# Delta-rule attention and two feed-forward stages: the second mixture's first units reordered, keys and queries turned by halves of the rows

## The diff under test

1. Keys and queries are turned by half the rows: 32 turns of 64 rows by 128 per set and tensor instead of 16 of 128 by 128. The first chunk's rows go to one PSUM bank, the second's to another; a gram product waits for the two copies of its chunk instead of all four.
2. In the last tile VectorE reads the logits in PSUM, not their copy. ScalarE's copy waits for that.
3. The ranks' matmuls stand one slice of the first unit's up earlier.
4. VectorE's order at the start of the second mixture: the low parts of h are split between and ahead of the parts of the table, both scalings by the gate come before `block_table`, the second unit's rows are split before it.
5. The second unit (blocks 2 and 3) takes the fullest expert's weights without the table, on every engine. The fullest expert counts at least two units. Its ids are loaded with an offset known early. The table has one column less.
6. The ids of blocks 4 and 5 are loaded once their offsets are known; the next expert's weights once blocks 4 and 5 are gathered, not 2 and 3. ScalarE and VectorE split the first expert's weights two or three slices sooner, with the pieces loaded sooner.

```diff
...
+FIRST_LOADS = {5: (0, 1), 6: (2, 3), 7: (4, 5), 8: (6,)}
...
-            def keys_t(t, m):
-                if m == 0:
+            def turned_rows(name, t, g):
+
+                to = [fill((name, t, 2 * g + c)) for c in range(2)]
+                for j in range(8):
+                    pair = 8 * g + j
+                    for c in range(2):
+                        mm = pe.transpose(to[c][0][:, CH * j:CH * j + CH],
+                                          kq_in_rows[half_p(c), 2 * pair:2 * pair + 2, :].rearrange("p a d -> p (a d)"),
+                                          ident[half_p(c), half_p(c)])
+                        if j == 7:
+                            mm.then_inc(to[c][1], 1)
+
+            def keys_t(t, g):
+                if g == 0:
                     pe.wait_ge(s.kq_in, 16 * (2 * t + 1))
-                b, done = fill(("KT", t, m))
-                for j in range(4):
-                    pair = 4 * m + j
-                    mm = pe.transpose(b[:, P * j:P * j + P], kq_in_rows[:, 2 * pair:2 * pair + 2, :].rearrange("p a d -> p (a d)"),
-                                      ident[:])
-                mm.then_inc(done, 1)
+                turned_rows("KT", t, g)
 
             def gram_k(t, c):
-                for m in range(4):
-                    pe.wait_ge(*is_drained(("KT", t, m)))
+                for g in range(2):
+                    pe.wait_ge(*is_drained(("KT", t, 2 * g + c)))
...
-                    if between is not None and f == 2:
+                    if between is not None and f == 1:
...
             block_t(Blk(0, 3))
+            pe_unit(Blk(0, 2), 1)
             pe.wait_ge(s.tab_rdy, 1)
 
             with pe.Fori(0, UNITS // 2 - 1) as i:
-                pe_unit(Blk(i, 2))
                 pe_unit(Blk(i, 4))
-            pe_unit(Blk(UNITS // 2 - 1, 2))
+                pe_unit(Blk(i, 6))
...
-                if n == TT - 1 and 5 <= f < 12:
+                if n == TT - 1 and f in FIRST_LOADS:
                     if f == 5:
                         sp.wait_ge(s.first_rdy, 1)
                     first = sp.value_load(first_i[0:1, 0:1], min_val=0, max_val=EXPERTS - 1)
-                    if f < 8:
-                        load_first_w1(first, f - 5)
-                    else:
-                        load_first_w2(first, f - 8)
+                    for piece in FIRST_LOADS[f]:
+                        if piece < KT:
+                            load_first_w1(first, piece)
+                        else:
+                            load_first_w2(first, piece - KT)
...
-            sp.wait_ge(s.at_rdy, 1)
             sp.wait_ge(s.scat, 16 * TOKT)
             sp.wait_ge(s.meta_rdy, 2)
             for x in (Blk(0, 2), Blk(0, 3)):
-                load_ids(x, list_at(sp, x))
+                load_ids(x, sp.value_load(first_i[0:1, 1 + x.n:2 + x.n], min_val=0, max_val=LIST - P))
+            sp.wait_ge(s.at_rdy, 1)
+            ids_of(Blk(0, 4))
+            ids_of(Blk(0, 5))
             sp.wait_ge(s.tab_rdy, 1)
             for par in range(2):
-                sp.wait_ge(xb_in[par], 32)
-            sp_unit(Blk(0, 0))
-            with sp.Fori(0, UNITS // 2 - 1) as i:
-                sp_unit(Blk(i, 2))
+                sp.wait_ge(xb_in[par], 48)
+            with sp.If(loads_next(sp, Blk(0, 0)) > 0):
+                load_next_w1(1, next_expert(Blk(0, 0)))
+                load_next_w2(1, next_expert(Blk(0, 0)))
+            ids_of(Blk(0, 6))
+            ids_of(Blk(0, 7))
+            with sp.Fori(0, UNITS // 2 - 2) as i:
                 sp_unit(Blk(i, 4))
-            sp_unit(Blk(UNITS // 2 - 1, 2))
+                sp_unit(Blk(i, 6))
...
-                act.activation(dst[:, 4 * m:4 * m + 4, :].rearrange("p a b -> p (a b)"), att_bank((name, t, m))[:], ACT.Copy
+                act.activation(dst[:, m // 2 * 8:m // 2 * 8 + 8, chunk(m % 2)], by_8(att_bank((name, t, m))[:]), ACT.Copy
...
+            for q in range(4):
+                relu(Blk(0, 2), q)
+            split_xt(Blk(0, 4))
+            split_xt(Blk(0, 5))
             act.wait_ge(s.tab_rdy, 1)
-            with act.If(changes(act, Blk(0, 2)) > 0):
-                change_w1(Blk(0, 0), Blk(0, 2))
+            with act.If(changes(act, Blk(0, 4)) > 0):
+                change_w1(Blk(0, 2), Blk(0, 4))
             with act.Fori(0, UNITS // 2 - 1) as i:
-                act_unit(Blk(i, 2))
                 act_unit(Blk(i, 4))
-            act_unit(Blk(UNITS // 2 - 1, 2))
+                act_unit(Blk(i, 6))
...
-                dve.wait_ge(s.acc_ev, SUB * n + SUB)
-                step(dve.tensor_tensor(lx[:], stage[:, :, DM:DX], bsel[:, SUB * n:SUB * n + SUB, :], ALU.add))
+                if n == TT - 1:
+                    dve.wait_ge(s.l2_mm, FT * TT)
+                    for i in range(SUB):
+                        mm = dve.tensor_tensor(lx[:, i, :], acc[i][:, DM:DX], bsel[:, SUB * n + i, :], ALU.add)
+                    mm.then_inc(s.last_logits, 1)
+                    dve.wait_ge(s.last_logits, 1)
+                else:
+                    dve.wait_ge(s.acc_ev, SUB * n + SUB)
+                    step(dve.tensor_tensor(lx[:], stage[:, :, DM:DX], bsel[:, SUB * n:SUB * n + SUB, :], ALU.add))
...
-            def units_of_experts():
+            def blocks_of_experts():
...
             choose(TT - 1)
-            rest_ht(Blk(0, 0), 0)
             take_ranks(TT - 1)
             place(TT - 1)
             gates(TT - 1)
+            rest_ht(Blk(0, 0), 0)
             keep_meta(Blk(0, 0))
             keep_meta(Blk(0, 1))
+            blocks_of_experts()
+            rest_ht(Blk(0, 0), 1)
             end = units_of_experts()
-            rest_ht(Blk(0, 0), 1)
-            block_offsets(end)
             rest_ht(Blk(0, 0), 2)
             rest_ht(Blk(0, 0), 3)
+            block_offsets(end)
+            gated(Blk(0, 0))
             experts_of_blocks()
-            block_table(end)
-            gated(Blk(0, 0))
+            gated(Blk(0, 1))
             take_next(Blk(0, 2))
             take_next(Blk(0, 3))
-            with dve.If(changes(dve, Blk(0, 2)) > 0):
-                change_w1(Blk(0, 2))
-            gated(Blk(0, 1))
+            block_table(end)
+            for q in range(4):
+                rest_ht(Blk(0, 2), q)
+            take_next(Blk(0, 4))
+            take_next(Blk(0, 5))
+            with dve.If(changes(dve, Blk(0, 4)) > 0):
+                change_w1(Blk(0, 4))
+            gated(Blk(0, 2))
+            gated(Blk(0, 3))
             with dve.Fori(0, UNITS // 2 - 1) as i:
-                dve_unit(Blk(i, 2))
                 dve_unit(Blk(i, 4))
-            dve_unit(Blk(UNITS // 2 - 1, 2))
+                dve_unit(Blk(i, 6))
 
             def tail(x):
                 with dve.If(has_tokens(dve, x) > 0):
```

More of the change, by code:

```diff
@@ L167, in build @@
         mx, emin, posf, total = (sb(x, [P, SUB]) for x in ("mx", "emin", "posf", "total"))
-        first_i = sb("first_i", [1, 3], I32)
+        first_i = sb("first_i", [1, 5], I32)
         after_constants = sb.at
@@ L241, in build @@
         PAD_E = RUNS // 2
-        NBK = BLOCKS + AHEAD
+        NBK = BLOCKS + 3
         sums = [sb(f"sums{i}", [1, PAD_E + RUNS]) for i in range(2)]
@@ L269, in build @@
         s = {x: sem(x) for x in (
-            "kq_in k_in v_in beta_in misc_in wi_in wo_in0 wo_in1 wo_in2 wo_in3 x_in rows_out list_out wt_in0 wt_in1 wt_in2 wt_in3 wt_mm wt_ev wx_mm wxt_rdy wx_done wg_zero inv_zero wx_hi_rdy wx_rdy last_ranks last_taken "
+            "kq_in k_in v_in beta_in misc_in wi_in wo_in0 wo_in1 wo_in2 wo_in3 x_in rows_out list_out wt_in0 wt_in1 wt_in2 wt_in3 wt_mm wt_ev wx_mm wxt_rdy wx_done wg_zero inv_zero wx_hi_rdy wx_rdy last_ranks last_taken last_logits "
             "x_part0 x_part1 x_part2 x0_rdy built ident_rdy pads_zero mask_rdy beta_tp beta_cp gram_t root_done norm_chain tm_zero scaled den_rdy inv_ch "
@@ L452, in gram_k, with queries_t @@
                             mm.then_inc(to[odd][1], 1)
-            def queries_t(t, m):
-                if m == 0:
+            def queries_t(t, g):
+                if g == 0:
                     pe.wait_ge(s.kq_in, 16 * (2 * t + 2))
[L457 to L462, removed]
+                turned_rows("QT", t, g)
             def betas():
@@ L471, in gram_q @@
             def gram_q(t, c):
-                for m in range(4):
-                    pe.wait_ge(*is_drained(("QT", t, m)))
+                for g in range(2):
+                    pe.wait_ge(*is_drained(("QT", t, 2 * g + c)))
                 if (t, c) == (0, 0):
@@ L610, in gate_weights @@
                     if f == FT - 4:
-                        for m in range(4):
-                            keys_t(1, m)
+                        for g in range(2):
+                            keys_t(1, g)
                     if f < FT:
@@ L701, in unit_down, with pe_unit @@
                     mm.then_inc(s.m2_mm, 1)
-            def pe_unit(x):
-                unit_up(x)
+            def pe_unit(x, count=None):
```

(100 more changed lines are left out.)

## The program it belongs to

```python
# q, k, v: (4, 8, 768, 48); beta: (4, 8, 768)
k_n = k / (np.linalg.norm(k, axis=-1, keepdims=True) + 1e-06)
for t in range(S):
    y[:, :, t] = einsum('bhd,bhde->bhe', q[:, :, t], state)
    v_old = einsum('bhde,bhd->bhe', state, k_n[:, :, t])
    state = state + beta[:, :, t, None, None] * einsum('bhd,bhe->bhde', k_n[:, :, t], v[:, :, t] - v_old)
x = y.transpose(0, 2, 1, 3).reshape(3072, 384)
h = x @ w_in                                    # 384 x 2048
x = np.maximum(0.01 * h, h) @ w_out             # 2048 x 384
logits = x @ w_gate + modality_bias[modality_id]   # 8 experts
e_idx, gate_w = argmax(logits), its softmax probability
for e in range(8):                              # w1: 384 x 1024, w2: 1024 x 384
    out[e_idx == e] = gate_w * (np.maximum(x @ w1[e], 0) @ w2[e])
```

## The kernel as it stood

| | |
|---|---|
| time, median of 3 runs | 896.56 us (893.7 to 897.33) |
| the profiled execution | 896.46 us, span 894.4 us |
| mean granted TensorE clock | 0.96 |
| PE busy | 823.8 us, 92% of the span |
| PEld busy | 748.3 us, 84% |
| DVE busy | 559.1 us, 63% |
| ACT busy | 336.7 us, 38% |
| POOL busy | 96.0 us, 11% |
| chain that ended last | PE 75%, DVE 10%, DMA 4%, ACT 4% |

### Its profile

The page is one execution under the profiler, slowest core; times in us unless marked ns, Lnnn a source line. Parts: engine busy times, 40 slices in busy tenths (PEclk is TensorE's granted clock), DMA queues, the critical chain, the costliest instruction groups (busy, mean ns, idle before and its releaser), DMA issues.

```text
span 894.4 us, 25969 instructions
## 1 busy us (share of the span) xinstructions
PE 823.8 (92%) x10817; PEld 748.3 (84%) x10818; DVE 559.1 (63%) x1615; ACT 336.7 (38%) x591; POOL 96.0 (11%) x104
## 2 busy tenths in 40 slices
PE   2686789999999999999999999999978999999995
PEld 2575668889888888888888988788877999999995
DVE  5969896888778867888587942453683223223342
ACT  5456136443544455344544343322501112111231
POOL 1000000000000200011000200121022221221131
PEclk9768799999999999999999999999988999999998
DMA  7954262256314661376124412428125111111100
GB/s 114 300 132 82 60 143 68 65 111 135 53 55 101 111 90 34 88 133 106 30 65 109 81 35 69 76 44 223 42 55 195 45 44 35 44 53 44 35 19 22
DMA packets 147661, 74.87 MB, mean 84 GB/s; under 512 B 113248, under 2 KB 143968, under 8 KB 147168
## 3 DMA queue, kind: packets, MB, share of 16 engines
q1 hardware_dynamic: 142480, 63.45, 32.7%
q0 software_dynamic: 4224, 9.48, 3.4%
q10 hardware_dynamic: 848, 0.39, 0.2%
HBM read 56.55 MB, written 13.21 MB: 78 GB/s over the span
## 4 chain that ended last, share of the span: by engine, by line
PE 75%; DVE 10%; DMA 4%; ACT 4%; SPq 3%; issue 3%; POOL 0%; DVEq 0%; POOLq 0%; ACTq 0%
PE bank L601 20%; PE bank L583 18%; PE bank L674 11%; PE bank L697 11%; PE bank L480 2%; PE bank L500 2%; PE bank L529 1%; PE bank L561 1%; ACT gram_d L1160 1%; PE bank L490 1%; PE bank L511 1%; PE bank L460 1%; DMA kq_in_rows<-in_k 1%; PE bank L544 1%; DMA wo_lo<-wo_lo_d 1%
## 5 line engine op out<-in xcount | busy, mean ns | idle before, releaser
L601 PE MATMUL bank<-wo_hi,g_hi 128*128 128x392 f32 x384 | 136.7, 356 | 6.6 <-DVE g_lo L1633 4.4
L601 PE MATMUL bank<-wo_hi,g_lo 128*128 128x392 f32 x384 | 131.8, 343 | 0.0
L601 PE MATMUL bank<-wo_lo,g_hi 128*128 128x392 f32 x384 | 131.8, 343 | 0.0
L583 PE MATMUL bank<-x_hi,wi_hi 128*128 128x512 f32 x288 | 119.6, 415 | 1.7 <-ACT g_raw L1237 1.4
L1628 DVE SCALAR_TENSOR_TENSOR g_raw<-g_raw 128x512 f32<-128x512 f32 x96 | 66.0, 688 | 82.8 <-ACT g_raw L1237 82.1
L1237 ACT ACTIVATE g_raw<-bank 128x512 f32<-128x512 f32 x96 | 57.3, 597 | 159.5 <-PE bank L583 159.3
L583 PE MATMUL bank<-x_lo,wi_hi 128*128 128x512 f32 x288 | 114.1, 396 | 0.0
L583 PE MATMUL bank<-x_hi,wi_lo 128*128 128x512 f32 x288 | 113.8, 395 | 0.0
L1244 ACT ACTIVATE g_hi<-g_raw 128x512 fp32r<-128x512 f32 x96 | 60.8, 633 | 114.0 <-DVE g_raw L1628 114.0
L1396 ACT ACTIVATE ht_hi<-bank 128x512 fp32r<-128x512 f32 x50 | 29.9, 597 | 168.6 <-PE bank L674 167.0
L674 PE MATMUL bank<-xt_hi,w_hi 128*128 128x256 f32 (+1 forms) x312 | 88.3, 283 | 2.4 <-DVE xt_lo L1821 1.4
(11 more groups left out here) (246 smaller groups left out, 1507.6 us busy)
## 6 DMA issues: line engine op xcount, KB each, us to landing
wo_lo<-wo_lo_d SPq DMA_DIRECT2D x80, 196.0 KB, 2.6
x_rows<-stage SPq DMA_DIRECT2D x24, 192.5 KB, 3.6
kq_in_rows<-in_k SPq DMA_DIRECT2D x6, 768.0 KB, 7.2
k_raw<-in_k SPq DMA_DIRECT2D x24, 192.0 KB, 5.6
vals<-in_v SPq DMA_DIRECT2D x48, 96.0 KB, 2.7
kq_in_rows<-in_q SPq DMA_DIRECT2D x6, 768.0 KB, 7.6
x_raw<-y_t SPq DMA_DIRECT2D x33, 96.0 KB, 2.4
wo_lo_d<-wo_lo SPq DMA_DIRECT2D x16, 196.0 KB, 2.1
```

The costliest lines, as they stand in the source:

```text
L583: mm = pe.matmul(bank[0][:], a[:, m, P * f:P * f + P], x[:, m, :], start=(m == 0 and x is x_hi and a is wi_hi), stop=(m == KT - 1 and a is ...
L601: mm = pe.matmul(acc[i][:, 0:DX], g[f % 2][:, P * i:P * i + P], w, start=(f == 0 and k == 0), stop=(f == FT - 1 and k == 2))
```

## Forecast, written ahead of the run

TensorE was taken to bound both places, waiting on a chain at the second mixture's start. About 7 us there and 2 us from half turns gave about 9 us off 896.6, so 888 us, range 880.5 to 895.5.

## Timing with the edit

Run time went down by 1.1%.

| | before | after |
|---|---|---|
| median | 895.13 us (893.24 to 897.33, 4 runs) | 885.69 us (883.4 to 887.25, 4 runs) |
| ratio | | 0.9888, 95% interval 0.9865 to 0.9911 |
| the profiled execution | 896.46 us, span 894.4 us | 883.4 us, span 881.4 us |
| mean granted TensorE clock | 0.96 | 0.983 |
| PE busy | 823.8 us | 812.6 us |

The kernel is 9.4 us faster. The profiled execution of after is the fastest of its four, so the difference of the spans, 13.0 us, is more than the typical one. On a second chip the same two kernels gave the ratio 0.9899 (0.988 to 0.9917). The 13.0 us lie in three places: the first up of the second mixture comes 5.1 us sooner (639.84 us instead of 644.93), the stretch from there to the third unit is 9.6 us shorter, and behind it 1.7 us are lost again (199.8 us to the end of the span instead of 198.1).

A forecast was written before the change was run, and what follows sets the result against it.

The forecast's parts named there:

- the start of the second mixture: Where TensorE waits for route, list, table, ids and gather: fewer stops and less slow clock, together about 7 us saved.
- each slow stretch: TensorE at granted clock 0.50 after two of the stops at the second mixture's start: about 4.5 us long, costing about 2.2 us.
- The second unit's start: Second mixture: the unit still needs its gather and VectorE's experts, starting at about 668 instead of 672.5; 4 to 5 us kept.
- The gather and the weights: Third unit's gather runs before the 3 MB of weights: a 1 to 2 us stop left, no slow clock, 2 to 3 us more.
- Earlier weights: Loading weights earlier was said to shorten no wait that the prediction saw.
- The half turns: Long stages: a pair costs about 80 ns instead of 152 if halves run side by side; 9 us less, 2 us counted.
- The rival by which half turns cost 19 us: Each half turn costs a whole one's 152 ns: about 908 us; chance of slower by over 0.5% was 0.08.

## Review

### Why the prediction was right, and which of its terms were not

**The main cause is the start of the second mixture, as forecast.** The prediction was 888 us (880.5 to 895.5), the measured median 885.69 us, 9.4 us less than before. From the first up to the third unit's first matmul TensorE took 51.40 and 49.38 us in two profiles of the kernel before and 41.76 and 42.28 us in two of the kernel after. The prediction gave this place 7 us; the traces show 7 to 9.6, and 5.9 to 8.8 once the 0.3 to 1.7 us that the next units lose are counted. It consists of stops and of the half clock behind them: in the first pair of profiles the stops for the low parts of h went from 4.61 to 0.72 us, the one for the third unit's gather from 2.52 to 0.67 us, and two stretches at granted clock 0.50 (1.2 GHz), some 6.7 us long each, disappeared. All stops together went from 8.6 to 4.0 us, so about 5 of the 9.6 us are the slow clock.

The prediction took each slow stretch as 4.5 us long and 2.2 us dear. TensorE worked 4.9 us in the first and 6.4 us in the second, which at half of that is 2.5 and 3.2 us. In the other profile of the kernel before the second was only 3.4 us long, or 1.7 us dear. So the term was too small for the second stretch of one profile and too large for that of the other. The traces also have the first up 3.6 to 5.2 us sooner in the kernel after, but in six traces with the same code ahead of it that moment lies between 639.8 and 646.4 us, and each of the two profiles of the kernel after shows the fastest of its executions. How much of the median's 9.4 us lies ahead of the second mixture stays open. That 9 us were forecast and 9.4 measured is in part luck.

**The second unit's start was sized well.** It was forecast some 23 us behind the first up, since it still waits for a gather and for VectorE's 4 us of table work. It came at 23.1 us, before at 27.5. With VectorE computing the whole table first, TensorE stood 5.07 us there and the unit came at 27.7 us, but the kernel as a whole took only 2.6 us more. With the low parts of h split late, two stops of 0.94 and 3.08 us returned and the kernel took 893.46 us, about 4.5 us above the kernel after by the ratios to the kernel before.

**The gather and the weights.** The prediction expected a stop of 1 to 2 us to remain, without the slow clock. It was 0.67 us in one profile and absent in the other. The two gathers of the third unit landed 7.8 and 7.4 us after issue in the two profiles before, beside the 3 MB of weights, and 3.2 and 3.1 us after issue now. With the weights issued first again it was 5.8 us, the stop 1.67 us, and the kernel about 2.3 us slower, at the edge of the intervals. Where the stop falls depends also on when TensorE gets there: an up at half clock reaches it later.

**Earlier weights were said to shorten no wait. That step was wrong in the trace, small in the time.** Two stops at the end of the feed-forward that the prediction had not looked at stand in the kernel before:

```profile
641.60 0.41 PE L601 MATMUL bank<-wo_hi,g_hi 128*128 128x392 f32 x1 [0.84 <-DVE g_lo L1633]
644.93 0.35 PE L674 MATMUL bank<-xt_hi,w_hi 128*128 128x256 f32 x1 [0.94 <-issue]
```

They are gone after, and return when weights, logits and ranks are late again; that it is the splits of the weights in the last slices which make them is argued, not shown. Between the fifth tile's end and the first up it is 72.3 and 72.1 us instead of 73.8 and 73.1. But with late weights, late logits and late ranks together the kernel took 886.8 us, ratio 0.9903 (0.9867 to 0.9939), which is no measured difference from the kernel after's 0.9899. In all seven traces with the earlier loads TensorE has another stop in the last tile, 0.3 to 1.8 us for `wo_lo`'s load, and in none without them.

**The half turns: right for the pair, wrong for the whole turn.** The prediction divided busy time by count, 152 ns for a whole turn, and took this for what a turn costs in the long stages. It reckoned 9 us from this and counted 2. The average takes in the 64 turns ahead of the feed-forward, which with the waits between them stretch over 17.6 us. Inside the feed-forward, between two matmuls of other lines, the traces show the cost. First the kernel before, then the kernel after, TensorE's timeline:

```profile
210.23 1.04 PE L438 MATMUL bank<-ident,kq_in_rows 128*128 128x128 f32 x8
211.02 0.48 PE L583 MATMUL bank<-x_hi,wi_hi 128*128 128x512 f32 x1
```

```profile
211.57 0.34 PE L604 MATMUL bank<-wo_hi,g_lo 128*128 128x392 f32 x1
211.85 0.71 PE L439 MATMUL bank<-ident,kq_in_rows 64*128 64x64 f32 x16
212.49 0.50 PE L586 MATMUL bank<-x_hi,wi_hi 128*128 128x512 f32 x1
```

Eight whole turns hold the queue for 0.79 us (211.02 less 210.23), 99 ns each. Sixteen half turns hold it for 0.64 us, 80 ns a pair, as forecast, but their first one comes 0.28 us behind the start of the matmul ahead instead of 0.18. A block gains 0.05 us, not 0.6, and the 16 blocks inside the feed-forward gain 0.9 us together in either pair of profiles (15.7 us before and 14.8 after, from the matmul ahead to the one behind). Tiles 2 to 5 took 372.4 us in both. The two row halves do run side by side: in the trace the two turns of a pair start 3 ns apart, and the next pair 62 ns later. The Trainium skill says that small matmuls at different tile positions of the array run concurrently ("TensorE: Matmul & The Clock Gate", section "Part 3: Packing small matmuls — row/col tiling"). The trace agrees, with these 3 ns. What more the half turns may gain lies ahead of the feed-forward. Its first up stood at 92.7 to 93.5 us in three traces with whole turns and at 90.1 to 92.4 us in eight with half turns. With whole turns put back the ratio was 0.9903 against 0.9899: not resolved. The rival by which half turns cost 19 us is refuted by the same numbers.

**How the gain divides among the edits is settled only in part.** By ratios: the old order at the start of the mixture alone, put back on VectorE and SyncE, gives back 0.28% (about 2.5 us), the old order with late weights, logits and ranks 0.48% (about 4.3 us). 0.53% (about 4.7 us) stay with the half turns and with the second unit that waits for no table and takes no branch on it. In the trace of that last kernel the stretch to the third unit is 46.70 us, 2.7 to 4.7 us less than before. There the second unit starts as late as before (27.58 us behind the first up), while the third comes 19.12 us later instead of 21.91: its gathers were issued 2.64 us after the second unit's first matmul instead of 3.18, the stop was 0.40 and 0.56 us instead of 2.13, and no half clock followed. Since whole turns put back cost next to nothing, this points to the freedom from the table. But no run took that away by itself, so this part is shown as a place, not as a single edit's worth. The single undoings do not add up either (0.50, 0.25 and 0.29% for h, weights and table, 0.28% for all three together with the late ids). They were measured on different chips, and each moves the moment at which TensorE meets the next wait; which of the two makes the difference no run shows.

### What to carry to other kernels

Where an engine waits for a chain of small steps, count the half clock behind each stop with the stop: here both together gave 7 to 9.6 us, though the stops themselves only went from 8.6 us to 4.0. Compare such a stretch and not the whole trace: ahead of it, the same code ended up to 6.5 us apart from trace to trace. Take the cost of a short instruction from the start of the next one in the stage where it matters, never from the busy time of a group divided by its count. Put a bulk load behind the small gather that a busy engine is about to need: 3.2 us to landing instead of 7.8.

### What the runs showed that was not expected

The clock's reaction to the same pattern of stops is not the same each time. In two profiles of the kernel after, TensorE's stops before the second unit were 0.49, 0.88 and 1.28 us, and 0.48, 0.97 and 1.17 us. The first kept the full clock; in the second the granted clock fell to 0.50 in the window 666 to 668 us. A gather that came later (stops of 2.77, 0.65 and 1.17 us, with whole turns) was followed by about 7 us around 0.50. So the kernel after stands at the edge of this, and differences of 1 to 3 us between its variants can come from the clock alone.
